# Six cluster products become four, half of the operand splits go to GpSimd, and a split moves five steps

### What is the reference?

```python
q_n = q / (norm(q) + 1e-06); k_n = k / (norm(k) + 1e-06); c_n = centroids / (norm(centroids) + 1e-06)
q_assign = argmax(einsum('bhsd,hcd->bhsc', q_n, c_n)); k_assign = argmax(einsum('bhsd,hcd->bhsc', k_n, c_n))
mask = q_assign[:, :, :, None] == k_assign[:, :, None, :]
scores = where(mask, D ** -0.5 * matmul(q, k.T), -1e9)
attn = softmax(scores)                       # rows; 1e-9 added to the sum
x = matmul(attn, v)                          # -> 1536 x 512
x = (x @ w1) * (x @ w2) @ w3 @ w_out         # 512 -> 1024 -> 1024 -> 512
h = x @ w_in                                 # 512 -> 2048
out = (max(h, 0) + alpha * min(h, 0)) @ w_out2
```

### What was edited?

The centroids' high and low parts now stand side by side in one window of 64 columns for a head, so that one product with q1 and one with k1 give both parts as rows of the result; GpSimd adds the two rows before the first reduction (a ninth step of the choice). The second head's turned operands are copied by ScalarE to a new buffer, raw, and GpSimd makes q1 and k1 from it. pick3 and the masks' DMAs stand at step 8 of 12 in place of 9. Splitting a finished pair (x_hi, x_lo) stands five steps later, but for the last pair. The values of an odd head are split one step later, the windows of the next heads are set at another step, the sync engine issues an even head's transfer behind the step's other ones, and the steps outside the loop are 16 in place of 11.

```diff
@@ -38,13 +38,14 @@
 TURNS = B * H // HB
 TILES = HB * T6
 LT, LW, LX = 4, 5, 6
-LEAD = 2 * T6 - 1
+LEAD = 16
 NPF, NPH = T6, 3
 W12_STEPS = (21, 24, 26, 28)
 LAYER1_STEPS = {24: (0, 0), 25: (0, 1), 26: (1, 0), 27: (1, 1)}
 EARLY_F = 2
 NAB = 4
 FILLS = 6
+X_LATER = 5
 def steps():
@@ -55,7 +56,7 @@
     j, m = c // 12 * 2, c % 12
     plan = {0: [("turned", j + 3, 0)], 1: [("turned", j + 3, 1)], 2: [("cluster", j + 2, 0)], 3: [("cluster", j + 2, 1)],
-            4: [("pick1", j + 2, 0)], 6: [("pick2", j + 2, 0)], 9: [("pick3", j + 2, 0)],
+            4: [("pick1", j + 2, 0)], 6: [("pick2", j + 2, 0)], 8: [("pick3", j + 2, 0)],
             10: [("turned", j + 4, 0)], 11: [("turned", j + 4, 1)]}.get(m, [])
     there = HB if last else 2 * HB if isinstance(it, int) and it == TURNS - 2 else 3 * HB
     return [(kind, head, half) for kind, head, half in plan if head < there]
@@ -127,8 +128,9 @@
         qk = [sb(f"qk{i}", [P, T6, 2, D], F32, attn) for i in range(2)]
         vn = [sb(f"vn{i}", [P, T6, D], F32, attn) for i in range(2)]
         v12 = [sb(f"v12_{i}", [P, T6, P], F32R, attn) for i in range(2)]
-        ctab = sb("ctab", [P, H, 2, 48], F32R, attn)
-        cwin = [sb(f"cwin{j}", [P, 2, 192], F32R, attn) for j in range(HB)]
+        ctab = sb("ctab", [P, H, 64], F32R, attn)
+        cwin = [sb(f"cwin{j}", [P, 256], F32R, attn) for j in range(HB)]
+        raw = sb("raw", [P, 2, HS], F32, attn)
         ct = sb("ct", [P, S], F32, attn)
         c16 = sb("c16", [P, 24, NCL], F32, attn)
         cmx = sb("cmx", [P, 24], F32, attn)
@@ -230,7 +233,7 @@
         POOL_SETUP = 16 + HB
         CEN_DVE = 6
-        CLUS = 8
+        CLUS = 9
         W12_EARLY = len(W12_STEPS)
         W34_EARLY = NF + 1
         X_FREE, FOLD_FREE = 2, 1
@@ -270,6 +273,10 @@
             return j // 2 % 2
+        def even_halves(it, j, half, first):
+
+            return 2 * j + half + 1 if first and j < 2 else 2 * pair(it, j) + half + 3
+
         def lo_rows(j):
             return x_rows(j + 1)
@@ -303,7 +310,10 @@
             def stack_first(it, j):
                 h = j % HB
-                sp.wait_ge(prep_free, fill_of(it, "turned", j, 1) + 1)
+                if j % 2 and j > 1:
+                    sp.wait_ge(split_done, 2 * pair(it, j))
+                else:
+                    sp.wait_ge(prep_free, fill_of(it, "turned", j, 1) + 1)
                 sp.dma_start(q2[h][0:D, :].bitcast(F32), k1[h][0:D, :].bitcast(F32)).then_inc(stacked1[h], 16)
                 sp.dma_start(k2[h][0:D, :].bitcast(F32), q1[h][D:P, :].bitcast(F32)).then_inc(stacked1[h], 16)
@@ -327,7 +337,8 @@
                 sp.wait_ge(drained, 2 * head(it, j) + (half + 1))
                 e, uses = parity_of(j), it + (j // 4 + 1)
                 if j % 2 == 0:
-                    sp.wait_ge(folded, FOLD_FREE + pair(it, j))
+                    if half == 0:
+                        sp.wait_ge(folded, FOLD_FREE + pair(it, j))
                     sp.dma_start(xo[0:64, half, :], xf[e][64:P, half, :]).then_inc(low_in[e], 16)
                 else:
                     sp.dma_start(xo[64:P, half, :], xq[0:64, half, :]).then_inc(join_in[e], 16)
@@ -351,9 +362,9 @@
                 load_v(it, j)
             def step(it, c, last, loads):
-                j, half = drained_now(c, last)
-                if j is not None:
-                    other_half(it, j, half)
+                out_head, out_half = drained_now(c, last)
+                if out_head is not None and out_head % 2:
+                    other_half(it, out_head, out_half)
                 if c % 12 in (5, 7) and c // 12 * 2 + 4 + c % 12 // 7 in loads:
                     next_qk(it, c // 12 * 2 + 4 + c % 12 // 7)
                 for kind, j, half in prepared(it, c, last):
@@ -365,6 +376,8 @@
                     elif kind == "pick3":
                         masks(it, j)
                         masks(it, j + 1)
+                if out_head is not None and out_head % 2 == 0:
+                    other_half(it, out_head, out_half)
                 j = inverted_now(c, last, 4)
                 if j is not None:
                     inverse_row(it, j)
@@ -454,7 +467,7 @@
             ordered(nc.gpsimd.iota(wts[:, :], pattern=[[-1, NCL]], base=NCL, channel_multiplier=0,
                                    allow_small_or_imprecise_dtypes=True))
             for j in range(HB):
-                ordered(nc.gpsimd.memset(cwin[j][:, :, :].bitcast(F32), 0.0))
+                ordered(nc.gpsimd.memset(cwin[j][:, :].bitcast(F32), 0.0))
             ordered(nc.gpsimd.memset(oh[:, :, :], 0.0))
             ordered(nc.gpsimd.memset(far[:, 0:1], 0.0))
             ordered(nc.gpsimd.memset(far[:, 1:3], 1.0))
@@ -467,9 +480,8 @@
             def window(it, j):
                 h = HB * ((it + j // HB) % 2) + j % HB
-                nc.gpsimd.tensor_tensor(cwin[j % HB][:, :, 64:112], ctab[:, h, :, :].bitcast(F32),
-                                        zero[:, 0:2].unsqueeze(2).to_broadcast([P, 2, 48]), ALU.add
-                                        ).then_inc(cwin_done, 1)
+                nc.gpsimd.tensor_tensor(cwin[j % HB][:, 64:128], ctab[:, h, :].bitcast(F32),
+                                        zero[:, 0:1].to_broadcast([P, 64]), ALU.add).then_inc(cwin_done, 1)
                 pool.wait_ge(cwin_done, head(it, j + 1))
             def split_v(it, j):
@@ -496,19 +508,32 @@
                     pool.wait_ge(clus_step, CLUS * pair + k)
                 if part == 1:
-                    pool.wait_ge(clus_step, CLUS * pair + 1)
-                    ordered_step(2, nc.gpsimd.tensor_tensor(c16[:, :, :], ct3[:, :, 0:NCL], over(cmx), ALU.subtract))
+                    pool.wait_ge(prep_free, FILLS * (pair + 1))
+                    ordered_step(1, nc.gpsimd.tensor_tensor(c16[:, :, :], ct3[:, :, 0:NCL], ct3[:, :, NCL:2 * NCL], ALU.add))
+                    pool.wait_ge(clus_step, CLUS * pair + 2)
+                    ordered_step(3, nc.gpsimd.tensor_tensor(c16[:, :, :], c16[:, :, :], over(cmx), ALU.subtract))
                     nc.gpsimd.tensor_tensor(spare[0:1, 0:2], zero[0:1, 0:2], zero[0:1, 0:2], ALU.add)
-                    ordered_step(3, nc.gpsimd.tensor_scalar(c16[:, :, :], c16[:, :, :], 0.0, None, ALU.is_ge))
-                    ordered_step(4, nc.gpsimd.tensor_tensor(c16[:, :, :], c16[:, :, :], weights, ALU.mult))
+                    ordered_step(4, nc.gpsimd.tensor_scalar(c16[:, :, :], c16[:, :, :], 0.0, None, ALU.is_ge))
+                    ordered_step(5, nc.gpsimd.tensor_tensor(c16[:, :, :], c16[:, :, :], weights, ALU.mult))
                 else:
-                    pool.wait_ge(clus_step, CLUS * pair + 5)
+                    pool.wait_ge(clus_step, CLUS * pair + 6)
                     nc.gpsimd.tensor_tensor(spare[0:1, 0:2], zero[0:1, 0:2], zero[0:1, 0:2], ALU.add)
-                    ordered_step(6, nc.gpsimd.tensor_scalar(cmx[:, :], cmx[:, :], far[:, 2:3], None, ALU.subtract))
-                    ordered_step(7, nc.gpsimd.tensor_tensor(c16[:, :, :], c16[:, :, :], over(cmx), ALU.subtract))
+                    ordered_step(7, nc.gpsimd.tensor_scalar(cmx[:, :], cmx[:, :], far[:, 2:3], None, ALU.subtract))
+                    ordered_step(8, nc.gpsimd.tensor_tensor(c16[:, :, :], c16[:, :, :], over(cmx), ALU.subtract))
                     nc.gpsimd.tensor_tensor(spare[0:1, 0:2], zero[0:1, 0:2], zero[0:1, 0:2], ALU.add)
-                    ordered_step(8, nc.gpsimd.tensor_scalar(oh[:, :, 0:NCL], c16[:, :, :], far[:, 0:1], far[:, 1:2],
+                    ordered_step(9, nc.gpsimd.tensor_scalar(oh[:, :, 0:NCL], c16[:, :, :], far[:, 0:1], far[:, 1:2],
                                                             ALU.max, ALU.mult))
+
+            def operands(it, j, half):
+
+                cols, n = slice(half * HS, (half + 1) * HS), 2 * pair(it, j) + half - 1
+                pool.wait_ge(prep_free, fill_of(it, "turned", j, half) + 1)
+                nc.gpsimd.tensor_tensor(q1[j % HB][:, cols], raw[:, half, :],
+                                        zero[:, 0:1].to_broadcast([P, HS]), ALU.add).then_inc(raw_done, 1)
+                pool.wait_ge(raw_done, n)
+                nc.gpsimd.tensor_tensor(k1[j % HB][:, cols], raw[:, half, :],
+                                        q1[j % HB][:, cols].bitcast(F32), ALU.subtract).then_inc(split_done, 1)
+                pool.wait_ge(split_done, n)
             def add_epsilon(it, j):
@@ -551,9 +576,15 @@
             def step(it, c, last):
                 j, t = divmod(c, T6)
                 out_head, u = finished(c)
-                for kind, h, _ in prepared(it, c, last):
+                for kind, h, half in prepared(it, c, last):
+                    if kind == "turned" and h % 2:
+                        operands(it, h, half)
                     if kind in ("pick1", "pick2"):
                         picks(it, h, int(kind[4]))
+                if c % 12 == 6 and (not last or j < HB):
+                    split_v(it, j)
```

(59 more changed lines are left out.)

### What did one profiled run look like?

The page is one execution under the profiler, slowest core; times in us unless marked ns, Lnnn a source line. Parts: engine busy times, 40 slices in busy tenths (PEclk is TensorE's granted clock), DMA queues, the critical chain, the costliest instruction groups (busy, mean ns, idle before and its releaser), DMA issues.

```text
span 766.8 us, 10682 instructions
## 1 busy us (share of the span) xinstructions
PE 749.4 (98%) x3810; PEld 646.8 (84%) x3810; DVE 417.1 (54%) x636; ACT 316.2 (41%) x627; POOL 153.9 (20%) x195
## 2 busy tenths in 40 slices
PE   5999999999999999899999999999999999999998
PEld 4888999999999998788888888888888888888886
DVE  4425999999999995542221162376433443434342
ACT  4325887887888886431211142242012101020112
POOL 2040644855855841400000000000000000000000
PEclk9999999999999999999999999999999999999999
DMA  9545465674685422320000022131001000010001
GB/s 301 154 111 131 101 147 131 135 168 115 129 173 122 100 61 81 103 83 1 0 1 1 0 83 82 55 110 56 0 1 51 5 1 1 1 55 1 1 0 56
DMA packets 64859, 55.74 MB, mean 73 GB/s; under 512 B 31520, under 2 KB 53040, under 8 KB 64816
## 3 DMA queue, kind: packets, MB, share of 16 engines
q1 hardware_dynamic: 64816, 55.16, 28.0%
HBM read 31.50 MB, written 3.19 MB: 45 GB/s over the span
## 4 chain that ended last, share of the span: by engine, by line
PE 80%; POOL 9%; issue 6%; DVE 2%; ACT 1%; DMA 1%; POOLq 0%; SPq 0%; ACTq 0%
PE slot L600 57%; PE acc L600 18%; PE slot L665 4%; POOL xf L529 1%; POOL v L484 1%; POOL xf L533 1%; POOL oh L510 1%; PE slot L713 1%; POOL v L480 1%; PE acc L613 1%; POOL xl L546 1%; DMA early<-in_moe_w_out 1%; POOL c L502 1%; POOL xh L539 1%; POOL c L503 1%
## 5 line engine op out<-in xcount | busy, mean ns | idle before, releaser
L600 PE MATMUL slot<-xh,w 128*128 128x512 f32 x768 | 248.2, 389 | 0.0
L600 PEld LDWEIGHTS slot<-xh,w 128*128 128x128 f32 x768 | 144.3, 188 | 30.0
L600 PE MATMUL slot<-xl,w 128*128 128x512 f32 x384 | 149.5, 389 | 0.0
L1065 ACT CAST gh<-gf 128x512 fp32r<-128x512 f32 x48 | 29.9, 623 | 203.2 <-PE acc L600 186.0
L1165 DVE TENSOR_REDUCE nm<-slot 128x1 f32<-128x768 f32 x96 | 91.3, 951 | 23.4 <-PE slot L600 22.7
L1171 DVE TENSOR_TENSOR pl<-slot,ph 128x384 fp32r<-128x384 f32 x192 | 97.6, 549 | 6.7 <-ACT ph L939 6.4
L939 ACT CAST ph<-slot 128x384 fp32r<-128x384 f32 x192 | 83.5, 488 | 40.9 <-PE slot L665 40.6
L931 ACT ACTIVATE pf<-slot,nm 128x768 f32<-128x768 f32 x96 | 87.9, 916 | 7.0 <-DVE nm L1165 7.0
L600 PEld LDWEIGHTS slot<-xl,w 128*128 128x128 f32 x384 | 72.2, 188 | 14.9
L600 PE MATMUL slot<-k,q 96*128 96x384 f32 (+1 forms) x384 | 83.5, 339 | 1.3 <-DMA k<-ct 1.1
L665 PE MATMUL slot<-ident,pf 128*128 128x128 f32 x576 | 81.4, 276 | 2.2 <-DVE pl L1171 2.0
(11 more groups left out here) (115 smaller groups left out, 1004.7 us busy)
## 6 DMA issues: line engine op xcount, KB each, us to landing
stage<-in_moe_w SPq DMA_DIRECT2D x16, 256.0 KB, 3.2
stage<-in_moe_w_in SPq DMA_DIRECT2D x16, 256.0 KB, 2.7
stage<-in_moe_w_out SPq DMA_DIRECT2D x16, 256.0 KB, 3.0
stage<-in_moe_w SPq DMA_DIRECT2D x6, 512.0 KB, 4.2
qk<-in_q SPq DMA_DIRECT2D x16, 192.0 KB, 3.9
qk<-in_k SPq DMA_DIRECT2D x16, 192.0 KB, 4.2
vn<-in_v SPq DMA_DIRECT2D x16, 192.0 KB, 3.6
q<-k SPq DMA_DIRECT2D x16, 192.0 KB, 3.2
```

What stands on the lines that cost most here:

```text
L600: return nc.tensor.matmul(o, a, b, start=start, stop=stop)
L1065: copy(gh[j % 2][:, :], gf[j % 2][:, :]).then_inc(gh_done, 1)
```

### What were the times without the change?

| | |
|---|---|
| time, median of 3 runs | 768.54 us (765.69 to 768.75) |
| profiled execution, its own time | 768.6 us |
| its span | 766.8 us |
| TensorE busy | 749.4 us (98%) |
| VectorE busy | 417.1 us (54%) |
| ScalarE busy | 316.2 us (41%) |
| GpSimd busy | 153.9 us (20%) |
| granted clock of TensorE, mean | 0.996 of full speed |

### What was predicted before the run?

TensorE was taken to set the pace in the attention steps. Products (5.5 us) and the masks' wait (1.1 us) gave 6.6 us, less 0.6 us for new waits: 762.5 us, with 8 chances in 10 for 759.5 to 767.

### Faster or slower?

The kernel after the change takes 759.48 us (median of 6 runs, 758.7 to 760.28); the kernel before took 768.64 us beside it (6 runs).

A forecast was written before the change was run, and what follows sets the result against it.

The forecast's parts named there:

- Direction: Whole kernel: faster by over 0.5% at 0.70, within 0.5% at 0.20, slower by over 0.5% at 0.10.
- main term: TensorE's attention steps: 32 products go, four in place of six in each of 16 halves, 5.5 us.
- Price of a product: TensorE, 384 columns: three quarters of the 229 ns of a 512-column product, 172 ns each, 5.5 us for 32.
- The listed mean of 357 ns: Profile's time for a 384-column product on TensorE; said to overlap its neighbours and so not be its price.
- Issuing the masks one step sooner: Attention steps: can take away the 1.1 us that scores wait for the masks.
- Small new waits: Allowance against the gain: 0.6 us of the 6.6 us given back.
- Step 4: GpSimd must finish its splits before adding hi and lo, while VectorE's reduction waits; some 0.5 us of slack.
- the slower end: Without step 4's slack VectorE stands 1.5 us in each of 7 pairs; 10.5 us lost, about 772.5 us.

### Why was the prediction right on the products and missed the size?

Direction and main term were right; the time, 759.48 us, came out 0.02 us below the range of 759.5 to 767, and 3.0 us below the forecast of 762.5. The main cause of the gain is the products: the four products alone took 6.7 us off (761.74 against 768.40).

- Price of a product, forecast as 0.172 us from the stretch where only products of 512 columns run, 5.5 us for 32: right. With the four products alone the two steps of each pair that lost two products each became 0.34 and 0.35 us shorter, 0.17 us a product, 4.9 us in the 14 such steps of the seven pairs; in the kernel after it was 0.31 and 0.34 us. The listed mean of 357 ns would have given twice that. The Trainium skill, Perfetto Trace Analysis, section Identifying the Most-Contended Engine, says that a matmul's busy share is not a measure of how near TensorE is to its limit; the traces agree, with 49.64 and 49.68 us busy of 50 for pairs of 29.4 and 28.1 us.
- "Issuing the masks one step sooner can take away the 1.1 us": this is the step that failed. Moving VectorE's turn and the masks from step 9 to step 8 was priced at 1.1 us, by the one wait that the profile listed for it, and brought some 4.2 us. It takes VectorE's turn of the one-hot rows (0.97 us) from a step followed by two heavy ones to a step followed by a light one. The two steps together fell from 4.99 to 4.59 us in the median, 3.2 us over the seven pairs. The last step of a pair (11), where the masks had been waited for, gave 1.6 us, and the step after the light one (10) took back 0.7. Of this 4.2 us, only the wait for the masks had been counted. That VectorE was the one that held those steps could be read from the trace before: in the step with the turn it had no idle time from one maximum to the next, 2.76 us, and with the turn gone that step took 1.86 us for the same products. The run with the low operands back on VectorE, without the long pairs, bears out the size: it took 11.3 us off the kernel before where the four products alone took 6.7; 1.0 us of the difference is clock.
- That gain was there only with two other moves that the forecast gave no weight. Moving the turn and the masks alone made the kernel before 4.7 us slower, as GpSimd split v in front of the second part of the choice (pick2) and VectorE's turn waited for the result in each pair; with v split at its old step the kernel after took 766.07 us. With the sync engine's transfer of an even head in front of the masks, it took 767.72 us: that transfer waits for GpSimd's fold, and the masks then start 5.2 us later.
- Small new waits, forecast at 0.6 us: too small. Two pairs of the kernel after take 28.9 and 28.6 us where their neighbours take 28.0, 1.5 us, since GpSimd's setting of four windows pushes the split of the second head's operands back. With the low operands back on VectorE these pairs take 28.0 and 28.3 us and the kernel 756.81 us. That the windows are what pushes is read from GpSimd's timeline; setting them two steps sooner took 759.84 us and changed nothing. The Trainium skill, Perfetto Trace Analysis, section Optimizing GPSIMD Operations, advises other engines over GpSimd where possible; the run with the low operands on VectorE agrees as far as it goes, 2.7 us less by the medians, of which 0.8 us is clock and about 1.1 us is seen in the pairs; the intervals overlap.
- Step 4, the tight place of the forecast, with 0.5 us of slack: it held. Step 4 takes 2.27 us after and 2.26 before, except behind the windows, where it took 3.04 and 2.72 us. So the risk named for the slower end was real but rare.
- A part that the forecast didn't count: TensorE ran at half its clock (1.2 of 2.4 GHz) in a few stretches of 3.4 us, near 293 and 317 us in the profiled execution before and near 19 us in the one after. Taken over all runs, span times one minus the mean granted clock is 3.0 us before and 1.9 us after, so some 1.1 us of the 9.2 came that way. Each of the three stretches starts behind a wait of TensorE (1.8, 2.3 and 2.1 us), but both kernels have waits at these three places (2.1, 1.8 and 2.3 us before; 2.1, 1.6 and 2.3 after), and not every one was followed by half the clock. What decides it stays open, and nothing shows that the change as such brought it.

Put together: 5.9 us for the products (6.7 measured alone, less some 0.8 of clock), 3.2 for the turn's place, 1.6 for the masks, 1.1 for the clock, less 1.5 for the long pairs and 0.7 for step 10, is 9.6 us, where 9.2 were measured. The parts are read from single profiled executions, so a few tenths of a microsecond are within what they can be off. Two parts made the kernel faster than forecast, the moved step (3.1 us more than its 1.1) and the clock (1.1), and the long pairs took 0.9 back. That the time came out as little as 0.02 us outside the range, with a term at a quarter of its size, is luck as much as a good forecast. The place of the turn, its neighbours in VectorE's steps, is argued from the timelines and borne out by the run with the turn in two halves, one in step 8 and one in step 9: these steps took 2.32 us each, and the four steps behind them fell by 0.06 to 0.08 us each.

### What carries over to other kernels?

When TensorE is shown as busy all the time, measure the length of each step by an instruction that every step has once, and compare it with steps of the same TensorE work. Another engine that has no idle time in a long step is the first suspect; moving its work to another step settles it, as here, where the step fell from 2.76 to 1.86 us. An instruction that is too long for its step is best put in front of a light step, or cut in two. Before moving an operation to a step earlier, or to an idle engine, follow the in-order queues that feed it: here the split of v in front of the choice cost 6.6 us, a transfer in front of the masks 8.2 us, and operand splits moved to a GpSimd that was 60% busy gained nothing.

### What did the runs show of the hardware?

A wait of TensorE can cost more than itself. With the finished pair's split at its old place it waited 12.1 us for k1, but the kernel took 18.8 us more. Around the longest wait (3.7 us, up to 159.94 us) the granted clock was 0.65 of full speed from 156.5 to 163 us, and 0.50 from 159 to 165 us; the products behind it, those of 384 columns, started 0.32 us apart in place of 0.17 to 0.18; over that kernel's runs the clock's share was 10.5 us against 1.9. With the sync engine's old order TensorE waited for the masks up to 1.8 us at a time, 7.9 us together, and the clock stayed full between 60 and 290 us. With the turn and the masks at step 9 in the kernel after, one such wait took 2.6 us, up to 150.11 us, and the clock was 0.50 from 150 to 153 us. The Trainium skill, TensorE: Matmul & The Clock Gate, section Part 1: The HAM clock gate, names two states of 1.2 and 2.4 GHz for the clock; the rows agree, with 0.50 and 1.00 of full speed granted.

On GpSimd, four windows of 0.29 us each took about 2.0 us of its time in the kernel after (148.90 to 150.84 us), as each waits for the one before and starts 0.5 us behind it.
